# Smaller GpSimd instructions, W2 rounded by ScalarE, and other steps for the softmax groups in a fused window-attention and two-FFN kernel

## The chip, the cores and the metric

One core of a Trainium2 chip runs the kernel; the other cores are idle. The metric is the device time of one execution in microseconds (us), as the median of several runs.

## The reference

```
# x [2, 4096, 192], weight_gen [2, 4096, 8 heads, 7 taps], two FFNs with w_in [192, 2048], w_out [2048, 192]
w   = exp(weight_gen - max);  w = w / (sum(w) + 1e-9)                 # softmax over the 7 taps
att[b, s, h, g] = sum_k w[b, s, h, k] * x_pad[b, s + k, h, g]         # causal window, 6 zeros before
h = att @ w_in1;  y = (h * cos(h)) @ w_out1                           # FFN 1
h = y @ w_in2;    out = max(0.01 h, h) @ w_out2                       # FFN 2
```
All in float32, 8192 tokens of width 192.

## The kernel before

**Tiles.** Each of the 128 partitions holds 64 consecutive tokens, cut into C = 16 chunks of J = 4; a chunk is 512 tokens. VectorE makes the attention of a chunk from 7 products (`tap`, line 282) and sums of them (`add`, line 288) in `prods`, TensorE transposes it, and both FFNs work on hidden rows x 512 tokens. The hidden dimension of 2048 is 8 units of 256 rows. To keep float32 accuracy every operand is split in a rounded part (`_hi`) and the rest (`_lo = value - hi`), and products are made of the pairs. Operands of 192 rows are split into 128 (`_a`) and 64 (`_b`).

**Iterations and steps.** Iteration i has 18 steps and runs FFN 1 of chunk i (steps 0 to 7, units q = 0 to 7) and FFN 2 of chunk i-1 (steps 8, 9, 10, 11, 12, 14, 15, 17, units q = 8 to 15). Step 13 transposes an output (from i = 2 on), step 16 (in iteration 0 step 8) an attention result. Iteration 0 has only FFN 1. Each engine's program is written out by hand in this order and runs strictly in it; semaphores are the only other thing that holds an instruction.

For a unit TensorE first fills a PSUM slot (`slot`, three in turn, by step modulo 3) with the first product and, LAG = 3 units later, adds the second product into `acc_a` and `acc_b` (`both_products`, line 940). Between them:
- FFN 1: ScalarE `whole` (603), VectorE `gate` (774), ScalarE sine (639), VectorE `gate` (788), ScalarE `g_hi` (548, the high part), VectorE `g_lo` (710, the low part).
- FFN 2: ScalarE leaky ReLU into `gate` (607, `first_read`), ScalarE `g_hi` (548), VectorE `g_lo` (710).

`first_read(i, step)` reads the unit of the next step, `pending_high` and `pending_low` treat the unit of the step before. The high part of a unit waits for the sum two units before, and the sum of a unit waits for its low part (`lo_ready`). Steps 13 and 16 hold no unit, so steps 14 and 17 have no pending high or low part. After the sum of unit 7, VectorE and ScalarE copy FFN 1's result out (step 9, in iteration 1 step 0 for chunk 0: `fold`, `mid_b`, `mid_a`), after unit 15 FFN 2's (step 1 of the next iteration: `fold`, `res_b`, `res_a`).

**Attention.** In iterations 1 and later VectorE makes the attention of chunk i+1 in steps 7 to 12 (`ATT_AT`), always after the step's other work. Chunk 0's is made by VectorE before everything else. Chunk 1's is shared: VectorE does the first two products (`ATT_DVE = 2`), GpSimd the next seven instructions, VectorE, held at step 5 of iteration 0 until they are done, the last two sums.

**Split of a chunk.** ScalarE (560, 562, at first also 566 for `x1_up`) makes the high parts from the transposed attention and VectorE (721, 724) the low parts, both at step 15 (in iteration 0 at step 7).

**Softmax groups.** The 64 tokens' weights are five groups, of 2, 1, 3, 5 and 5 chunks. Groups 0 and 1 are made before the first step. Groups 2, 3 and 4 are made at the (iteration, step) of `SOFT_START` (VectorE: maximum, subtraction), `EXP_AT` (ScalarE: table load, exp, table load back to the sine) and `SOFT_END` (VectorE: sum, + 1e-9, reciprocal, product). Each stands at the end of `step_of` (622 for ScalarE, 760 for VectorE), before the step's attention items.

**Weights.** ScalarE rounds W1, and GpSimd makes its low parts (480) and those of the `out` weights (484), four pieces, each after ScalarE's rounding of it (686, `out_high`), which stands before the first read and at the end of steps 0 to 2. After the attention of chunk 1 and the low part of unit 6, GpSimd does the same for W2 by itself: copies and roundings (502, 509, 511, 518) and subtractions (505, 513, 521). TensorE waits for W1's low parts unit by unit in iteration 0 and for W2's at units 8 to 15 of iteration 1. Later GpSimd only copies `x1_up` and `x2_up`, in order behind W2.

Of the kernel before, what the change touches and what calls it, by code (L numbers as in the profile page):

```python
# [55 lines left out]
def window_attention_two_ffn(nc, x, weight_gen, w_in1, w_out1, w_in2, w_out2, out):  # L56
# [96 lines left out]
    with ctx:  # L153
# [118 lines left out]
        def attention(c, engine):  # L272
# [6 lines left out]

            def tap(k, to):  # L280
                w = taps_w[:, c * J * heads:(c + 1) * J * heads, k]
                engine.tensor_tensor(  # L282
                    prods[:, to, :].rearrange("p (r g) -> p r g", g=group),
                    view[:, k * heads:(k + J) * heads, :],
                    w.unsqueeze(2).to_broadcast([P, J * heads, group]), ALU.mult).then_inc(att, 1)

            def add(to, a, b):
                engine.tensor_tensor(prods[:, to, :], prods[:, a, :], prods[:, b, :],  # L288
                                     ALU.add).then_inc(att, 1)
# [27 lines left out]
            def add_pairs():  # L317
                add(slice(0, 2), slice(0, 2), slice(2, 4))
# [31 lines left out]
        W2_PIECES = [slice(n, n + PIECE) for n in range(0, hidden, PIECE)]  # L350
        OUT_PIECES = [slice(f, f + 4) for f in range(0, TILES, 4)]
# [5 lines left out]

        HI_PIECES = [slice(a * UNIT, b * UNIT) for a, b in ((0, 2), (2, 5), (5, 8))]
        LO_PIECES = [slice(a * UNIT, b * UNIT) for a, b in ((1, 2), (2, 5), (5, 8))]

        def first_lows(cols):
# [6 lines left out]
        SOFT_START, EXP_AT, SOFT_END = [[(1, 9), (2, 14), (3, 14)], [(1, 13), (2, 16), (3, 16)],  # L368
                                        [(1, 15), (3, 9), (4, 9)]]
# [85 lines left out]
        def _(pool):  # L455
# [21 lines left out]
            for n, cols in enumerate(LO_PIECES):  # L477
                pool.wait_ge(w1_hi, 2 * (n + 1))
                for k, (lo, raw, hi) in enumerate(first_lows(cols)):
                    pool.tensor_tensor(lo, raw, hi, ALU.subtract).then_inc(w1_lo, 1)  # L480
            for n, f in enumerate(OUT_PIECES):
                pool.wait_ge(w1_hi, 2 * len(HI_PIECES) + 2 * (n + 1))
                for high, low, raw in out_parts(W1, f):
# [11 lines left out]
            pool.wait_ge(att, ATT_STEPS + ATT_DVE)  # L495
# [4 lines left out]
            pool.wait_ge(w2_loaded[0], 16)  # L500
            for n, cols in enumerate(W2_PIECES):
                pool.tensor_copy(W2.in_a_hi[:, cols], W2.in_a_raw[:, cols])\
                    .then_inc(w2_hi, 1)
                pool.wait_ge(w2_hi, n + 1)
                pool.tensor_tensor(W2.in_a_lo[:, cols], W2.in_a_raw[:, cols],
                                   W2.in_a_hi[:, cols].bitcast(FP32), ALU.subtract).then_inc(w2_lo, 1)
            every = slice(0, hidden)
            pool.wait_ge(w2_loaded[1], 32)
# [195 lines left out]
        def _(dve):  # L704
# [142 lines left out]
            for step in range(STEPS):  # L847
                step_of(0, step)
                if 0 < step < ATT_DVE:
                    first_two[step]()  # L850
# [349 lines left out]
```

## Time and profile before

| | us |
|---|---|
| median of 3 runs (lowest, highest) | 1177.13 (1176.45, 1179.05) |
| the profiled execution | 1180.46 |
| its span | 1178.7 |
| TensorE busy | 1151.8 |
| VectorE busy | 905.8 |
| ScalarE busy | 738.6 |
| GpSimd busy | 94.8 |

The profile is of one execution. PE is TensorE's matrix product, PEld its weight load, DVE VectorE, ACT ScalarE, POOL GpSimd, SP the queue that issues the transfers. A busy time says how long an engine had an instruction under way, not that it was needed then: an idle engine costs nothing unless TensorE, or what TensorE waits for, waits for it. Times of timeline rows are from the start of the span. Instructions of one engine that follow each other overlap by about 0.1 us in them.

### The profile page before, as it was taken

The numbers are of one execution on the slowest core, as the hardware profiler recorded it, in microseconds if no ns is written. First come the engines' busy times: TensorE is split into PE (matmuls) and PEld (weight loads), VectorE is DVE, ScalarE is ACT, GpSimd is POOL, SyncE is SP. The second block draws the span as 40 slices with busy tenths as digits, with TensorE's granted clock in tenths as the row PEclk, the third lists the DMA queues.
The fourth block names the chain that finished last, engine by engine and source line by source line (L and its number), as shares of the span: only waits on it lengthen the run. The fifth ranks groups of instructions, "written<-read, shape, count | busy, mean of one in ns | idle before, by whom it ended". The sixth has DMA issues, their size and how long they took to land.

```text
span 1178.7 us, 23306 instructions
## 1 busy us (share of the span) xinstructions
PE 1151.8 (98%) x10180; PEld 960.2 (81%) x10180; DVE 905.8 (77%) x857; ACT 738.6 (63%) x809; POOL 94.8 (8%) x87
## 2 busy tenths in 40 slices
PE   7879999999999999999999999999999999999998
PEld 5658888887878888888888888888888888888876
DVE  7778798787987869688686978868698786968533
ACT  5657675766847657575665756557575665757544
POOL 4764000000000000000000000000000000000000
PEclk9879999999999999999999999999999999999999
DMA  9400101001010010100001010010101001000000
GB/s 268 144 2 1 34 1 37 12 1 48 1 46 3 1 48 2 48 1 17 32 2 48 2 48 1 1 48 1 48 1 48 2 1 48 1 14 1 9 7 28
DMA packets 15277, 32.68 MB, mean 28 GB/s; under 512 B 5068, under 2 KB 9546, under 8 KB 14920
## 3 DMA queue, kind: packets, MB, share of 16 engines
q1 hardware_dynamic: 15176, 31.19, 8.4%
q8 instruction: 81, 1.33, 0.5%
q14 instruction: 20, 0.16, 0.0%
HBM read 24.89 MB, written 6.29 MB: 26 GB/s over the span
## 4 chain that ended last, share of the span: by engine, by line
PE 90%; DVE 4%; ACT 2%; POOL 2%; issue 1%; ACTq 0%; DVEq 0%; POOLq 0%
PE slot L940 41%; PE acc_a L940 27%; PE acc_b L940 18%; DVE g_lo L710 1%; PE slot L1136 1%; POOL prods L282 1%; DVE gate L774 1%; POOL prods L288 1%; PE acc_b L913 0%; DVE prods L282 0%; PE slot L885 0%; ACT gate L607 0%; ACT L656 0%; ACT whole L603 0%; PE slot L872 0%
## 5 line engine op out<-in xcount | busy, mean ns | idle before, releaser
L940 PE MATMUL acc_a<-g_hi,out_hi_lo 64*128 64x512 f32 x2000 | 698.9, 389 | 0.0
L710 DVE TENSOR_TENSOR g_lo<-gate,g_hi 128x1024 fp32r<-128x1024 f32 x256 | 319.7, 1249 | 115.8 <-ACT g_hi L548 115.2
L940 PEld LDWEIGHTS acc_a<-g_hi,out_hi_lo 64*128 64x128 f32 x2000 | 369.6, 185 | 36.0
L940 PE MATMUL acc_b<-g_hi,out_hi_lo 64*128 64x512 f32 x1000 | 389.8, 390 | 8.9 <-DVE g_lo L710 7.5
L940 PE MATMUL acc_a<-g_lo,out_hi_lo 64*128 64x512 f32 x1000 | 388.1, 388 | 0.0
L940 PE MATMUL acc_b<-g_lo,out_hi_lo 64*128 64x512 f32 x1000 | 387.8, 388 | 0.0
L548 ACT ACTIVATE g_hi<-gate 128x1024 fp32r<-128x1024 f32 x256 | 271.4, 1060 | 104.4 <-PE acc_b L940 82.9
L940 PE MATMUL slot<-x_a_hi,in_a_lo 64*128 64x512 f32 x1024 | 300.8, 395 | 1.6 <-DVE gate L788 1.3
L940 PE MATMUL slot<-x_a_hi,in_a_hi 64*128 64x512 f32 x1024 | 297.2, 388 | 0.0
L940 PE MATMUL slot<-x_a_lo,in_a_hi 64*128 64x512 f32 x1024 | 297.1, 388 | 0.0
L940 PE MATMUL slot<-x_b,in_b_hi 64*128 64x512 f32 x1024 | 296.9, 387 | 0.2 <-DVE x_b L724 0.2
L607 ACT ACTIVATE gate<-slot 128x1024 f32<-128x1024 f32 x128 | 130.9, 1023 | 130.0 <-PE slot L940 94.9
L940 PEld LDWEIGHTS acc_b<-g_hi,out_hi_lo 64*128 64x128 f32 x1000 | 184.8, 185 | 33.8 <-DVE g_lo L710 9.8
L940 PEld LDWEIGHTS acc_a<-g_lo,out_hi_lo 64*128 64x128 f32 x1000 | 185.0, 185 | 17.8
L940 PEld LDWEIGHTS acc_b<-g_lo,out_hi_lo 64*128 64x128 f32 x1000 | 185.0, 185 | 16.4
L774 DVE SCALAR_TENSOR_TENSOR gate<-slot,whole 128x1024 f32<-128x1024 f32 x128 | 156.2, 1220 | 50.3 <-ACT whole L603 49.6
L603 ACT ACTIVATE whole<-slot 128x1024 int32<-128x1024 f32 x128 | 131.0, 1023 | 69.3 <-PE slot L940 69.3
L788 DVE SCALAR_TENSOR_TENSOR gate<-slot,gate 128x1024 f32<-128x1024 f32 x128 | 156.4, 1222 | 6.7 <-ACT gate L639 5.0
L940 PEld LDWEIGHTS slot<-x_a_hi,in_a_lo 64*128 64x128 f32 x1024 | 143.0, 185 | 22.5 <-PE slot L940 2.9
L639 ACT ACTIVATE gate<-gate 128x1024 f32<-128x1024 f32 x128 | 135.5, 1058 | 35.8 <-DVE gate L774 33.2
L940 PEld LDWEIGHTS slot<-x_b,in_b_hi 64*128 64x128 f32 x1024 | 142.5, 185 | 18.9 <-DVE x_b L724 0.5
L940 PEld LDWEIGHTS slot<-x_a_lo,in_a_hi 64*128 64x128 f32 x1024 | 142.5, 185 | 18.6 <-DVE x_a_lo L721 0.2
(87 smaller groups left out, 1058.0 us busy)
## 6 DMA issues: line engine op xcount, KB each, us to landing
x_win<-in_x SPq DMA_DIRECT2D x14, 960.0 KB, 4.7
out<-result SPq DMA_DIRECT2D x16, 384.0 KB, 2.4
out_raw<-in_moe_w_out SPq DMA_DIRECT2D x2, 1024.0 KB, 14.1
taps_w<-in_weight_gen SPq DMA_DIRECT2D x2, 560.0 KB, 8.2
out_raw<-in_moe_w_out SPq DMA_DIRECT2D x2, 512.0 KB, 11.0
in_a_raw<-in_moe_w_in SPq DMA_DIRECT2D x1, 1024.0 KB, 9.0
in_b_raw<-in_moe_w_in SPq DMA_DIRECT2D x2, 512.0 KB, 10.8
in_a_raw<-in_moe_w_in SPq DMA_DIRECT2D x2, 384.0 KB, 6.3
```

Source lines behind the costliest of these rows:

```text
L282: engine.tensor_tensor(prods[:, to, :].rearrange("p (r g) -> p r g", g=group), view[:, k * heads:(k + J) * heads, :], w.unsqueeze(2).to_br ...
L288: engine.tensor_tensor(prods[:, to, :], prods[:, a, :], prods[:, b, :], ALU.add).then_inc(att, 1)
L548: nc.scalar.activation(g_hi[:, q % 2, :], gate[:, q % 2, :], ACT.Copy)\
L603: nc.scalar.activation(whole[:, q % 2, :], slot, ACT.Identity, bias=0.25)\
L607: nc.scalar.activation(gate[:, q % 2, :], slot, ACT.Prelu, alpha=0.01)\
L639: nc.scalar.activation(gate[:, q % 2, :], gate[:, q % 2, :], ACT.Sin, scale=TURN).then_inc(cos_ready, 1)
L710: nc.vector.tensor_tensor(g_lo[:, q % 2, :], gate[:, q % 2, :], g_hi[:, q % 2, :].bitcast(FP32), ALU.subtract)\
L774: nc.vector.scalar_tensor_tensor(gate[:, q % 2, :], slot, 0.25, whole[:, q % 2, :], ALU.add, ALU.subtract)\
L788: nc.vector.scalar_tensor_tensor(gate[:, q % 2, :], slot, RADIANS, gate[:, q % 2, :], ALU.mult, ALU.mult)\
L940: return nc.tensor.matmul(to, w[rows, :], x[rows, :], start=start, stop=stop)
L1136: nc.tensor.matmul(slots[LAG - 1][:, 0, :], g_hi[:, 0, N + k % 2 * P:N + (k % 2 + 1) * P], g_hi[:, 0, 0:N], start=True, stop=True)
```

## The change

GpSimd: products and sums of the attention of chunk 1 are cut in two (384 columns; a sum of two pairs into four instructions); low parts of W1 go by unit (256 and 128 columns), `out` low parts in three instructions of 256 columns, W2's in pieces of 256. Before its part of that attention it waits for the softmax weights, the window and chunk 0's attention, no longer for VectorE's first two products (the first sum still does). It no longer rounds or copies W2.
ScalarE: rounds `out` piece 1 before its first read, too, and pieces 2 and 3 one step sooner each; rounds W2 (`in_a` after step 5 and `in_b` after step 6 of iteration 0, the `out` pieces after steps 8 to 11 of iteration 1); makes its exponentials at (1, 10), (3, 10) and (4, 10).
VectorE: makes its first two products of chunk 1 after steps 1 and 2; starts the softmax groups at (1, 8), (2, 13), (3, 14) and ends them at (1, 13), (3, 13), (4, 13).

```diff
             view = window[:, :, :].rearrange("p t (h g) -> p (t h) g", g=group)
+            parts = 2 if c == 1 and engine is nc.gpsimd else 1
+            cuts = [slice(n * row // parts, (n + 1) * row // parts) for n in range(parts)]
             def tap(k, to):
                 w = taps_w[:, c * J * heads:(c + 1) * J * heads, k]
-                engine.tensor_tensor(
-                    prods[:, to, :].rearrange("p (r g) -> p r g", g=group),
-                    view[:, k * heads:(k + J) * heads, :],
-                    w.unsqueeze(2).to_broadcast([P, J * heads, group]), ALU.mult).then_inc(att, 1)
+                for cols in cuts:
+                    at = slice(cols.start // group, cols.stop // group)
+                    ins = engine.tensor_tensor(
+                        prods[:, to, cols].rearrange("p (r g) -> p r g", g=group),
+                        view[:, k * heads + at.start:k * heads + at.stop, :],
+                        w[:, at].unsqueeze(2).to_broadcast([P, at.stop - at.start, group]), ALU.mult)
+                ins.then_inc(att, 1)
             def add(to, a, b):
-                engine.tensor_tensor(prods[:, to, :], prods[:, a, :], prods[:, b, :],
-                                     ALU.add).then_inc(att, 1)
+                for cols in cuts:
+                    ins = engine.tensor_tensor(prods[:, to, cols], prods[:, a, cols], prods[:, b, cols],
+                                               ALU.add)
+                ins.then_inc(att, 1)
             def start():
...
             def add_pairs():
-                add(slice(0, 2), slice(0, 2), slice(2, 4))
+                if parts == 1:
+                    add(slice(0, 2), slice(0, 2), slice(2, 4))
+                    return
+                for n in range(2):
+                    for cols in cuts:
+                        ins = engine.tensor_tensor(prods[:, n, cols], prods[:, n, cols],
+                                                   prods[:, n + 2, cols], ALU.add)
+                ins.then_inc(att, 1)
             def after(n, then):
...
         W2_PIECES = [slice(n, n + PIECE) for n in range(0, hidden, PIECE)]
+        W2_A, W2_B = 8, 4
         OUT_PIECES = [slice(f, f + 4) for f in range(0, TILES, 4)]
...
                     (w.out[:, f, 0:DA], w.out[:, f, dim + DB:], w.out_raw[:, f, dim + DB:])]
+        def out_low_parts(w, f):
+            last, first = out_parts(w, f)
+            return [last, [t[:, 0:2, :] for t in first], [t[:, 2:4, :] for t in first]]
         HI_PIECES = [slice(a * UNIT, b * UNIT) for a, b in ((0, 2), (2, 5), (5, 8))]
-        LO_PIECES = [slice(a * UNIT, b * UNIT) for a, b in ((1, 2), (2, 5), (5, 8))]
         def first_lows(cols):
...
         SOFT_ROWS = [slice(a * J * heads, b * J * heads) for a, b in SOFT_CHUNKS]
-        SOFT_START, EXP_AT, SOFT_END = [[(1, 9), (2, 14), (3, 14)], [(1, 13), (2, 16), (3, 16)],
-                                        [(1, 15), (3, 9), (4, 9)]]
+        SOFT_START, EXP_AT, SOFT_END = [[(1, 8), (2, 13), (3, 14)], [(1, 10), (3, 10), (4, 10)],
+                                        [(1, 13), (3, 13), (4, 13)]]
+        def piece_of_unit(u):
+            return [n for n, cols in enumerate(HI_PIECES) if cols.start <= u * UNIT < cols.stop][0]
         def softmax_operands(n):
...
             pool.wait_ge(soft, 8)
-            for n, cols in enumerate(LO_PIECES):
-                pool.wait_ge(w1_hi, 2 * (n + 1))
-                for k, (lo, raw, hi) in enumerate(first_lows(cols)):
+            for u in range(1, len(FIRST_UNITS)):
+                pool.wait_ge(w1_hi, 2 * (piece_of_unit(u) + 1))
+                for lo, raw, hi in first_lows(slice(u * UNIT, (u + 1) * UNIT)):
                     pool.tensor_tensor(lo, raw, hi, ALU.subtract).then_inc(w1_lo, 1)
...
                 pool.wait_ge(w1_hi, 2 * len(HI_PIECES) + 2 * (n + 1))
-                for high, low, raw in out_parts(W1, f):
+                for high, low, raw in out_low_parts(W1, f):
                     pool.tensor_tensor(low, raw, high.bitcast(FP32), ALU.subtract)\
...
                 pool.tensor_copy(x2_up[DB:P, :], mid_b[:, :]).then_inc(x2_up_ready, 1)
-            pool.wait_ge(att, ATT_STEPS + ATT_DVE)
+            pool.wait_ge(own_loaded[1], 16)
+            pool.wait_ge(halo_loaded[1], 64)
+            pool.wait_ge(soft, 6)
+            pool.wait_ge(att, ATT_STEPS)
+            pool.wait_ge(filled, 1)
             for instruction in list(attention(1, pool))[ATT_DVE:ATT_POOL]:
...
             pool.wait_ge(lo_ready, unit(0, 6) + 1)
-            pool.wait_ge(w2_loaded[0], 16)
-            for n, cols in enumerate(W2_PIECES):
-                pool.tensor_copy(W2.in_a_hi[:, cols], W2.in_a_raw[:, cols])\
-                    .then_inc(w2_hi, 1)
-                pool.wait_ge(w2_hi, n + 1)
+            for n in range(W2_A):
+                cols = slice(n * hidden // W2_A, (n + 1) * hidden // W2_A)
+                pool.wait_ge(w2_hi, cols.start // PIECE + 1)
                 pool.tensor_tensor(W2.in_a_lo[:, cols], W2.in_a_raw[:, cols],
                                    W2.in_a_hi[:, cols].bitcast(FP32), ALU.subtract).then_inc(w2_lo, 1)
-            every = slice(0, hidden)
-            pool.wait_ge(w2_loaded[1], 32)
-            pool.tensor_copy(b_lows(W2.in_b_lo_raw, every), b_pairs(W2.in_b_raw, every)).then_inc(w2_raw, 1)
-            pool.wait_ge(w2_raw, 1)
-            pool.tensor_copy(W2.in_b_hi[:, :], W2.in_b_raw[:, :]).then_inc(w2_hi, 1)
             pool.wait_ge(w2_hi, len(W2_PIECES) + 1)
-            pool.tensor_tensor(b_lows(W2.in_b_lo, every), b_lows(W2.in_b_lo_raw, every),
-                               b_pairs(W2.in_b_hi, every).bitcast(FP32), ALU.subtract).then_inc(w2_lo, 1)
-            pool.wait_ge(w2_loaded[2], 32)
+            for n in range(W2_B):
+                cols = slice(n * hidden // W2_B, (n + 1) * hidden // W2_B)
+                pool.tensor_tensor(b_lows(W2.in_b_lo, cols), b_lows(W2.in_b_lo_raw, cols),
+                                   b_pairs(W2.in_b_hi, cols).bitcast(FP32), ALU.subtract)\
+                    .then_inc(w2_lo, 1)
             for n, f in enumerate(OUT_PIECES):
-                for high, _, raw in out_parts(W2, f):
-                    pool.tensor_copy(high, raw).then_inc(w2_hi, 1)
-                pool.wait_ge(w2_hi, len(W2_PIECES) + 3 + 2 * n)
-                for high, low, raw in out_parts(W2, f):
-                    pool.tensor_tensor(low, raw, high.bitcast(FP32), ALU.subtract)\
-                        .then_inc(w2_lo, 1)
-            pool.wait_ge(w2_lo, len(W2_PIECES) + 1 + 2 * len(OUT_PIECES))
+                pool.wait_ge(w2_hi, len(W2_PIECES) + 1 + 2 * (n + 1))
+                for high, low, raw in out_low_parts(W2, f):
+                    pool.tensor_tensor(low, raw, high.bitcast(FP32), ALU.subtract).then_inc(w2_lo, 1)
+            pool.wait_ge(w2_lo, W2_A + W2_B + 3 * len(OUT_PIECES))
             up_of_second(1)
...
                     nc.scalar.activation(high, raw, ACT.Copy).then_inc(w1_hi, 1)
+            def second_in_a_high():
+                act.wait_ge(w2_loaded[0], 16)
+                for cols in W2_PIECES:
+                    nc.scalar.activation(W2.in_a_hi[:, cols], W2.in_a_raw[:, cols], ACT.Copy)\
+                        .then_inc(w2_hi, 1)
+            def second_in_b_high():
+                every = slice(0, hidden)
+                act.wait_ge(padded, 4)
+                act.wait_ge(w2_loaded[1], 32)
+                nc.scalar.activation(b_lows(W2.in_b_lo_raw, every), b_pairs(W2.in_b_raw, every), ACT.Copy)\
+                    .then_inc(w2_raw, 1)
+                act.wait_ge(w2_raw, 1)
+                nc.scalar.activation(W2.in_b_hi[:, :], W2.in_b_raw[:, :], ACT.Copy).then_inc(w2_hi, 1)
+            def second_out_high(n):
+                act.wait_ge(w2_loaded[2], 32)
+                for high, _, raw in out_parts(W2, OUT_PIECES[n]):
+                    nc.scalar.activation(high, raw, ACT.Copy).then_inc(w2_hi, 1)
             out_high(0)
+            out_high(1)
             first_read(-1, STEPS - 1)
...
                     step_of(i, step)
-                    if i == 0 and step + 1 < len(OUT_PIECES):
-                        out_high(step + 1)
+                    if i == 0 and step + 2 < len(OUT_PIECES):
+                        out_high(step + 2)
+                    if (i, step) == (0, 5):
+                        second_in_a_high()
+                    if (i, step) == (0, 6):
+                        second_in_b_high()
+                    if i == 1 and 8 <= step < 8 + len(OUT_PIECES):
+                        second_out_high(step - 8)
             for step in range(STEPS + LAG):
...
             first_two = list(attention(1, dve))
-            first_two[0]()
             for step in range(STEPS):
                 step_of(0, step)
-                if 0 < step < ATT_DVE:
-                    first_two[step]()
+                if 0 < step <= ATT_DVE:
+                    first_two[step - 1]()
                 if step == ATT_END:
...
                 if i == 0 and q < 8:
-                    piece = 0 if q < 2 else 1 if q < 5 else 2
-                    pe.wait_ge(w1_hi, 2 * (piece + 1))
+                    pe.wait_ge(w1_hi, 2 * (piece_of_unit(q) + 1))
                     if q == 0:
...
                     else:
-                        pe.wait_ge(w1_lo, 2 * (piece + 1))
+                        pe.wait_ge(w1_lo, 2 * q)
                 if q == 8 and i == 1:
-                    pe.wait_ge(w2_lo, len(W2_PIECES) + 1)
+                    pe.wait_ge(w2_lo, W2_A + W2_B)
             def wait_for_tokens(i, q, term):
...
                 if i == 0 and q % 2 == 0:
-                    pe.wait_ge(w1_out_lo, q + 2)
+                    pe.wait_ge(w1_out_lo, 3 * (q // 2 + 1))
                 if i == 1 and q >= 8 and q % 2 == 0:
-                    pe.wait_ge(w2_lo, len(W2_PIECES) + 1 + q - 8 + 2)
+                    pe.wait_ge(w2_lo, W2_A + W2_B + 3 * ((q - 8) // 2 + 1))
                 if q in (0, 8) and i > 0:
...
```

## Rows read from the trace of the kernel before

**Rows 1.** The page's busy times: engine, busy us, share, instructions.
```profile
PE 1151.8 (98%) x10180; PEld 960.2 (81%) x10180; DVE 905.8 (77%) x857; ACT 738.6 (63%) x809; POOL 94.8 (8%) x87
```

**Rows 2.** The waits, TensorE's: engine, line, releaser: us in total, times, longest.
```profile
PE acc_b L940 <- DVE g_lo L710: 7.5, 5, 2.5
...
PE slot L872 <- DVE prods L288: 4.9, 1, 4.9
...
PE acc_b L940 <- DVE res_b L745: 1.4, 2, 0.7
```

**Rows 3.** Stretches: busy us of each engine, granted clock, DMA share, GB/s.
```profile
84.00:86.00 2.00, 0.40 (x2) 0.40 (x4) 2.00 (x2) 0.38 (x1) 2.00 (x3) 0.79 0.00 0
...
86.00:88.00 2.00, 2.00 (x12) 1.51 (x12) 2.00 (x3) 1.21 (x2) 1.92 (x3) 0.50 0.03 8
```

**Rows 4.** GpSimd's timeline: start us, us, engine, line, operation, [idle before <- releaser].
```profile
20.95 0.73 POOL L480 TENSOR_TENSOR in_a_lo<-in_a_raw,in_a_hi 128x256 fp32r<-128x256 f32 x1 [14.31 <-DVE taps_w L827]
...
21.64 0.46 POOL L480 TENSOR_TENSOR in_b_lo<-in_b_lo_raw,in_b_hi 128x128 fp32r<-128x128 f32 x1
...
43.34 4.04 POOL L282 TENSOR_TENSOR prods<-x_win,taps_w 128x768 f32<-128x768 f32 x2
...
47.45 4.39 POOL L288 TENSOR_TENSOR prods<-prods 128x1536 f32<-128x1536 f32 x1
...
55.92 3.47 POOL L288 TENSOR_TENSOR prods<-prods 128x1536 f32<-128x1536 f32 x1
...
59.47 1.54 POOL L282 TENSOR_TENSOR prods<-x_win,taps_w 128x768 f32<-128x768 f32 x1
...
82.10 2.37 POOL L513 TENSOR_TENSOR in_b_lo<-in_b_lo_raw,in_b_hi 128x1024 fp32r<-128x1024 f32 x1
```

**Rows 5.** VectorE's timeline, 60 to 83 us.
```profile
61.04 1.95 DVE L288 TENSOR_TENSOR prods<-prods 128x768 f32<-128x768 f32 x2 [6.98 <-POOL prods L282]
...
69.69 1.22 DVE L710 TENSOR_TENSOR g_lo<-gate,g_hi 128x1024 fp32r<-128x1024 f32 x1
...
82.37 3.18 DVE L710 TENSOR_TENSOR g_lo<-gate,g_hi 128x1024 fp32r<-128x1024 f32 x1
```

**Rows 6.** ScalarE's timeline, 66 to 68 us.
```profile
66.03 0.59 ACT L560 ACTIVATE x_a_hi<-slot 128x512 fp32r<-128x512 f32 x1
...
67.77 1.06 ACT L548 ACTIVATE g_hi<-gate 128x1024 fp32r<-128x1024 f32 x1
```

**Rows 7.** ScalarE's timeline, the exponentials of iteration 1, and one of iteration 3.
```profile
124.98 1.03 ACT L607 ACTIVATE gate<-slot 128x1024 f32<-128x1024 f32 x1 [1.90 <-DVE g_lo L710]
...
125.91 1.05 ACT L548 ACTIVATE g_hi<-gate 128x1024 fp32r<-128x1024 f32 x1
...
135.69 1.28 ACT L661 ACT_TABLE_LOAD   x1
...
136.98 0.77 ACT L661 ACTIVATE taps_w<-taps_w 128x672 f32<-128x672 f32 x1
...
139.17 1.00 ACT L607 ACTIVATE gate<-slot 128x1024 f32<-128x1024 f32 x1
...
289.47 1.14 ACT L661 ACTIVATE taps_w<-taps_w 128x1120 f32<-128x1120 f32 x1
```

**Rows 8.** TensorE's timeline, four instructions.
```profile
71.88 0.39 PE L940 MATMUL acc_b<-g_hi,out_hi_lo 64*128 64x512 f32 x1
...
129.12 0.39 PE L940 MATMUL slot<-x_a_hi,in_a_lo 64*128 64x512 f32 x2
...
268.65 0.49 PE L940 MATMUL acc_b<-g_hi,out_hi_lo 64*128 64x512 f32 x1 [1.24 <-DVE g_lo L710]
...
285.92 0.39 PE L940 MATMUL slot<-x_a_hi,in_a_lo 64*128 64x512 f32 x2
```

**Rows 9.** VectorE's timeline, iteration 3: softmax end, and the token split.
```profile
262.46 1.30 DVE L816 TENSOR_REDUCE scratch<-taps_w 128x160 f32<-128x1120 f32 x1
...
283.55 0.68 DVE L724 TENSOR_TENSOR x_b<-slot,x_b 64x512 fp32r<-64x512 f32 x1
```

## The prediction, made before the changed kernel had run

> **What bounds the kernel now.** Read the page's busy times first: TensorE is busy for 98% of the span [rows 1], so a change elsewhere is worth only what it takes from, or adds to, TensorE's idle time and to the time at its lower clock. The waits come second. They list what TensorE waited for [rows 2]: 7.5 us in five waits for VectorE's low parts, 4.9 us once for the last sum of the first GpSimd attention, 1.4 us in two waits for `res_b`. The first transfers apart, that is nearly all. Third, the clock by stretches [rows 3]: after TensorE had idled 2.50 us the granted clock is 0.79, then 0.50 (1.2 GHz), and back after 3 us of work. The timelines of GpSimd [rows 4], VectorE [rows 5, 9], ScalarE [rows 6, 7] and TensorE [rows 8] then say what each wait hung on.
>
> **The sum is made against the profiled execution**, 1180.46 us (span 1178.7), which is 3.3 us above the median of the three runs, 1177.13; the difference found is put on both. A step of TensorE with a fill and a sum lasts 4.31 us (129.12 [rows 8] to 133.43); its sum begins 1.14 us after its first fill (1.24 after a transpose).
>
> **1. GpSimd's pieces, up to the end of the first GpSimd attention.** A subtraction of 256 columns took 0.73 us and one of 128 took 0.46 [rows 4], so 2.1 ns a column and about 0.19 fixed, 0.14 of which remains when they follow each other (0.69 from start to start). W1's low parts become 14 instructions instead of 6, and the `out` parts 12 instead of 8. On the other side ScalarE rounds `out` piece 1 before its first read and so each later piece a step sooner, and GpSimd no longer stands idle for them (it did before 31.67, 35.3 and 41.38). Worked through: low parts end at 29.05 us, the four `out` pieces at 39.5 plus 1.1 for the low part that VectorE runs between them, and the attention gets going at 41.5 once VectorE's second tap is through. Before, its start at 43.34 [rows 4] became effective at 44.46, behind a VectorE subtraction. So 3.0 us are gained. Against it: five taps in two (0.7 us) and two adds in four (0.84) add 1.55 us, and a third low part of VectorE (1.1) falls inside. Net 0.3 us earlier; bounds 2.5 earlier (pieces at no fixed cost, no third low part) and 2.5 later (each cut costing the whole 0.19 and a hand-over lost to VectorE each time). TensorE itself gets ahead in this stretch (the first tap no longer stands in front of VectorE's `gate`, though the second `out` rounding now holds ScalarE's first read by 0.9), but it then only waits longer for the attention: worth nothing.
>
> **2. W2 rounded by ScalarE at steps 5 and 6.** The two 1024-column pieces at step 5 (1.9 us) are hidden: ScalarE sat idle 9 us there, VectorE being held by the attention until 61.04 [rows 5]. Those at step 6 are not. ScalarE's 512 columns took 0.59 us and its 1024 took 1.06 [rows 6], 0.9 ns a column; with overlap 1024 and 2176 columns come to 0.98 + 0.05 + 1.93 = 2.95 us. They stand right before the split of token chunk 1, which started at 66.03 with no idle before it [rows 6]; it moves to 69.0. The split's last ScalarE half ends at 70.05, VectorE's two low halves at 71.5, its `gate` at 72.65, its low part of unit 6 (69.69 before [rows 5]) at 73.85. TensorE wanted that at 71.88 [rows 8]: 2.0 us of new idle time (bounds 0, if the order of VectorE's work is not what holds, and 2.95). It may cost TensorE its higher clock for 3.4 us of work, 1.7 us lost; I give that one half: 0.9.
>
> **3. VectorE against GpSimd at 82 us.** VectorE's low part usually takes 1.21 us; the one started at 82.37 took 3.18, because GpSimd's 1024 columns (82.10, 2.37 us [rows 4]) ended at 84.45 and only then did 1.1 us of work pass [rows 5]. TensorE idled 2.50 for it and then ran at 1.2 GHz for 3 us, 1.5 lost [rows 3]. Now the wait is at most one 256-column piece, 0.7 us: TensorE waits 0.6 to 1.3 us instead of 2.66, so 1.7 saved, and 1.5 of clock: 3.2 us (bounds 1.0 and 4.0). The Trainium skill, SBUF — State Buffer, "SBUF: two separate sides", says the port pair that GpSimd and VectorE share is held for a whole instruction by whichever starts first, for VectorE when it has two SBUF inputs. By that rule smaller pieces shorten the wait, as I take it; if the pair were shared out by bandwidth, piece size would not matter and this term would be near 0.
>
> The opening together: -0.3 + 2.0 + 0.9 - 3.2 = -0.6 us.
>
> **4. The exponentials at step 10.** Before, they stand at steps 13 and 16, whose next step has no high part to compute. At step 10 the next thing in ScalarE's queue is the high part of unit 10, which VectorE's low part and TensorE at step 14 wait for. The block runs 135.69 to 139.17 [rows 7]: 3.48 us with 672 columns (exp 0.77), 3.86 with 1120 (exp 1.14).
> Iteration 1: ScalarE's read of unit 11 (124.98 [rows 7]) comes at 125.6, since the `out` rounding of step 9 (0.93) pushes the high part before it. Block from 126.6 to 130.1; `out` rounding of step 10 to 131.05; high part (125.91 before [rows 7]) to 132.1; low part, with at most one GpSimd piece in its way, to 133.6. TensorE's step 14 starts at 129.12 [rows 8], and its sum needs it at 130.26: 3.3 us of idle time. The exp's old price goes (0.27). A gap of this size cost the clock at 83 us; 1.5. Together +3.0 and +1.5.
> Iteration 3: with the softmax end gone from step 9 (it began at 262.46 [rows 9] and made TensorE wait 1.24 [rows 8]) the read of unit 11 comes at 265.65, the block ends at 270.54, the low part at 272.86; TensorE wants it at 272.17: 0.7. VectorE, which from 261.13 to 285.5 went from one instruction to the next without idle time, now has 1.0 + 3.45 us of it waiting for highs, and its work is not less: softmax end (4.05) and softmax start (2.7) both stand before the split at step 15. That was done by 284.23 [rows 9] for TensorE's fill at 285.92 [rows 8]; now it ends at 288.7 for a fill due at 285.2. x_a_lo, x_b and the low part behind them cost 2.35 + 0.5 + 0.7 = 3.6 us, and about 1.5 of clock.
> Iteration 4: no softmax start there: 0.7 + 0.8 = 1.5 us instead of 1.28.
> Removed besides: the two waits for `res_b` behind the exponentials of step 16, 1.4 [rows 2]; and 1.24 + 1.28 of step 9, part of the 7.5 [rows 2].
> Sum: 3.3 - 0.27 + 0.7 + 3.6 + 1.5 - 1.4 - 2.52 = +4.9, clock +3.0. Bounds: -4.2 (all three blocks free) and +11 (each gap twice at the low clock).
> In this order the `out` low parts on GpSimd come from 117.4 on, 2.1 us a piece; TensorE wants the first at 121.6, so they are in time by 1 us, nothing if late by less. `x2_up` for chunk 1 is not wanted before iteration 2.
>
> Total: -0.6 + 4.9 + 3.0 = +7.3, so 1187.8 for a profiled execution, 1184.4 as a median.
>
> **A rule that speaks against the change.** The table load took 1.28 us [rows 7], and starts 0.02 after the activation before it has ended; exp follows at once. The Trainium skill, ScalarE: Activation LUTs, "What ACT_TABLE_LOAD costs", adds a drain of about 1.38 us to each load, about 2.66 in all. By that the block would be 2.8 us longer and each of the three gaps as much: about 1192. The rows have the whole block without it; I keep them and give the rule 0.02.
>
> **Rivals.**
> *Faster (0.15).* ScalarE's slack swallows the block. It idled 1.90 and 1.82 us before its reads of units 11 and 12 and 4.3 us in iteration 3; this decides if high part 10 begins by 128.0 instead of 131.05. Then only the removals count, -4.2, and the opening -0.6 to -3: 1170 to 1173. Against: the block is 3.5 to 3.9 us long, engines keep their order, and the `out` rounding stands behind it.
> *No change (0.2).* The gaps come but the clock does not fall in them, and the opening gains 3 us since GpSimd's small pieces leave VectorE free and step 6 is hidden: +4.9 - 3 = +2, 1175 to 1179.5. For: a gap of 1.24 left the clock alone. Against: one of 2.50 did not.
> *The opening goes wrong (0.08).* The cuts cost GpSimd 2.5 us, step 6 costs 2.95 and the clock: 1190 to 1193.
> *The forecast (0.55)*, 1180 to 1190; the drain 0.02.
>
> About 2.4 us, 0.2%, is what a measurement can tell from no change. Slower than that is the forecast, the bad opening and the drain, 0.65; same 0.2; faster 0.15. The range for 8 in 10 reaches from 1173 to 1190.5.
>
> **What would show it.** TensorE idle for about 3 us at step 14 of iteration 1 (near 130 us), with ScalarE's table loads just before; a wait for `x_b` or `x_a_lo` of 2 to 3 us at the start of iteration 4; 2 us near 72 us behind `in_b_hi` on ScalarE; no wait above 1.3 us near 82; no `res_b` waits; lower clock near each large gap. If TensorE has no wait at step 14, part 4 is wrong and with it the sign. If the attention ends more than 2.5 us off 61, part 1 is.

## The result: 10 us slower, and the profile after

| | before | changed |
|---|---|---|
| median, us | 1176.82 (4 runs, 1176.45 to 1179.05) | 1187.07 (4 runs, 1186.19 to 1194.80) |
| ratio | | 1.0098, 95% interval 1.0054 to 1.0142 |
| profiled execution (span), us | 1180.46 (1178.7) | 1187.24 (1185.5) |

The four runs of before are the three of the table above and one more.

It is 1.0% slower, as forecast (1184.4, range 1173 to 1190.5). The two profiled executions differ by 6.8 us, where the sum said 7.3; the medians differ by 10.25. The 3.5 between the two is a finding of its own (e5).

The page's busy times and the waits of TensorE after (engine, line, releaser: us in total, times, longest), which answer to [rows 1] and [rows 2]:

```profile
PE 1154.8 (97%) x10180; PEld 955.1 (81%) x10180; DVE 903.1 (76%) x857; ACT 747.0 (63%) x821; POOL 94.7 (8%) x111
...
PE acc_b L987 <- DVE g_lo L758: 9.6, 8, 3.2
...
PE slot L919 <- DVE prods L296: 4.6, 1, 4.6
PE slot L987 <- DVE x_a_lo L769: 2.2, 2, 1.8
...
PE slot L987 <- DVE x_b L772: 0.6, 3, 0.2
PE slot L987 <- ACT x_a_hi L581: 0.5, 1, 0.5
```

The waits for `res_b` are gone. `g_lo` has eight waits instead of five and a longest of 3.2 us; the token split (`x_a_hi`, `x_a_lo`, `x_b`) is new.

*Iteration 1.* ScalarE's timeline, then TensorE's, then the stretches (busy us of each engine, granted clock, DMA share, GB/s):

```profile
126.31 1.28 ACT L682 ACT_TABLE_LOAD   x1
127.61 0.77 ACT L682 ACTIVATE taps_w<-taps_w 128x672 f32<-128x672 f32 x1
...
129.79 0.92 ACT L727 ACTIVATE out_hi_lo<-out_raw 128x256 fp32r<-128x256 f32 x2
130.62 1.04 ACT L569 ACTIVATE g_hi<-gate 128x1024 fp32r<-128x1024 f32 x1
```
```profile
133.33 0.79 PE L987 MATMUL acc_b<-g_hi,out_hi_lo 64*128 64x512 f32 x1 [3.22 <-DVE g_lo L758]
```
```profile
133.00:136.00 3.00, 2.67 (x12) 2.17 (x14) 2.97 (x3) 2.63 (x4) 1.57 (x2) 0.50 0.03 5
136.00:139.00 3.00, 3.00 (x16) 2.33 (x14) 3.00 (x3) 0.17 (x1) 3.00 (x3) 0.50 0.00 0
139.00:142.00 3.00, 3.00 (x29) 2.50 (x26) 2.93 (x4) 1.98 (x2) 1.16 (x1) 1.00 0.46 110
```

The high part of unit 10, at 125.91 before [rows 7], stands behind the exponentials and a rounding and starts at 130.62; TensorE idles 3.22 us. The clock falls to 1.2 GHz (0.50 of full speed) about 1 us before the gap ends and stays there to 139 us, almost 7 us in all, and 5.7 of them are TensorE's work.

*Iteration 3*, VectorE's timeline, then TensorE's:

```profile
276.12 1.23 DVE L758 TENSOR_TENSOR g_lo<-gate,g_hi 128x1024 fp32r<-128x1024 f32 x1 [3.42 <-ACT g_hi L569]
...
285.04 1.31 DVE L864 TENSOR_REDUCE scratch<-taps_w 128x160 f32<-128x1120 f32 x1
...
292.40 0.68 DVE L772 TENSOR_TENSOR x_b<-slot,x_b 64x512 fp32r<-64x512 f32 x1
```
```profile
277.40 0.49 PE L987 MATMUL acc_b<-g_hi,out_hi_lo 64*128 64x512 f32 x1 [0.82 <-DVE g_lo L758]
...
292.43 0.50 PE L987 MATMUL slot<-x_a_lo,in_a_hi 64*128 64x512 f32 x2 [1.78 <-DVE x_a_lo L769]
```

VectorE stands 3.42 us waiting for a high part and then does all its softmax work before the split, which ends at 293.1 (284.2 before [rows 9]).

*Opening*, ScalarE's timeline, then TensorE's, GpSimd's and VectorE's (for [rows 6], [rows 8], [rows 4] and [rows 5]):

```profile
65.12 1.05 ACT L719 ACTIVATE in_b_lo_raw<-in_b_raw 128x1024 f32<-128x1024 f32 x1
66.20 2.02 ACT L722 ACTIVATE in_b_hi<-in_b_raw 128x2176 fp32r<-128x2176 f32 x1
68.13 0.57 ACT L581 ACTIVATE x_a_hi<-slot 128x512 fp32r<-128x512 f32 x1
```
```profile
73.06 0.50 PE L987 MATMUL acc_b<-g_hi,out_hi_lo 64*128 64x512 f32 x1 [1.66 <-DVE g_lo L758]
```
```profile
58.42 1.68 POOL L288 TENSOR_TENSOR prods<-x_win,taps_w 128x384 f32<-128x384 f32 x2
```
```profile
85.30 1.22 DVE L758 TENSOR_TENSOR g_lo<-gate,g_hi 128x1024 fp32r<-128x1024 f32 x1
```

### The profile page after: what moved, and what is told of

It reads as the page before. It is cut to its first block, busy times and chain, and to the rows that moved or that the text cites. A ratio compares the mean times of both kernels' runs of the same rounds, so it can differ in the third digit from the quotient of the medians.

```text
span 1185.5 us, 23345 instructions
## 1 busy us (share of the span) xinstructions
PE 1154.8 (97%) x10180; PEld 955.1 (81%) x10180; DVE 903.1 (76%) x857; ACT 747.0 (63%) x821; POOL 94.7 (8%) x111
## 3 DMA queue, kind: packets, MB, share of 16 engines
q8 instruction: 81, 1.33, 0.5%
## 4 chain that ended last, share of the span: by engine, by line
PE 87%; DVE 6%; POOL 3%; ACT 3%; issue 1%; DMA 0%; ACTq 0%; POOLq 0%
PE slot L987 40%; PE acc_a L987 27%; PE acc_b L987 18%; DVE g_lo L758 1%; DVE prods L296 1%; POOL prods L288 1%; DVE prods L288 1%; POOL out_hi_lo L509 1%; POOL prods L332 1%; ACT g_hi L569 0%; ACT gate L628 0%; POOL in_a_lo L505 0%; ACT L677 0%; ACT L682 0%; PE slot L932 0%
## 5 line engine op out<-in xcount | busy, mean ns | idle before, releaser
L758 DVE TENSOR_TENSOR g_lo<-gate,g_hi 128x1024 fp32r<-128x1024 f32 x256 | 316.4, 1236 | 125.7 <-ACT g_hi L569 125.2
```

What stands on the lines that cost most here:

```text
L758: nc.vector.tensor_tensor(g_lo[:, q % 2, :], gate[:, q % 2, :], g_hi[:, q % 2, :].bitcast(FP32), ALU.subtract)\
```

## The experiments

All medians below stand against the kernel before on the same chip: 1176.92 us for e1 to e4, 1177.1 for e5 to e8, 1176.93 for e9 to e12.

**e1: the old softmax steps.** The opening and the rounding remain.
```diff
-        SOFT_START, EXP_AT, SOFT_END = [[(1, 8), (2, 13), (3, 14)], [(1, 10), (3, 10), (4, 10)],
-                                        [(1, 13), (3, 13), (4, 13)]]
+        SOFT_START, EXP_AT, SOFT_END = [[(1, 9), (2, 14), (3, 14)], [(1, 13), (2, 16), (3, 16)],
+                                        [(1, 15), (3, 9), (4, 9)]]
```


> The changed kernel with the three softmax lists of before (exponentials at (1,13), (2,16), (3,16), ends at (1,15), (3,9), (4,9)). Theory A (the exponentials at step 10 and the full VectorE queue behind them cost the time, the opening is worth little): TensorE's waits of 3.2 us at step 14 of iteration 1, and of 0.8, 1.8 and 0.8 in iteration 3, are gone; the waits of 1.24 for g_lo and 0.7 for res_b, twice each, are back; about 1177 us, within 2 us of the kernel before. Rival B (the rounding of W2 on ScalarE, above all the out pieces at steps 8 to 11 of iteration 1 with GpSimd behind them, costs the time): the wait at step 14 of iteration 1 stays at over 1.5 us, and 1182 us or more.

Measured 1182.72, ratio 1.0037 (1.0023 to 1.0051): the waits of 3.2, 0.8 and 1.8 went and the old ones came back, as A said, but 5.8 us remained, which it did not say. Against the trace of e5 (the kernel before once more, below) TensorE loses 3.1 us of it up to 100 us and 2.8 in iteration 1. TensorE, then VectorE, at the end of iteration 1:

```profile
135.72 0.49 PE L987 MATMUL acc_b<-g_hi,out_hi_lo 64*128 64x512 f32 x1 [0.69 <-DVE g_lo L758]
139.63 0.47 PE L987 MATMUL acc_a<-g_hi,out_hi_lo 64*128 64x512 f32 x1 [1.34 <-DVE prods L296]
```
```profile
135.59 1.48 DVE L288 TENSOR_TENSOR prods<-x_win,taps_w 128x768 f32<-128x768 f32 x1
137.11 2.37 DVE L296 TENSOR_TENSOR prods<-prods 128x768 f32<-128x768 f32 x2
```

In the trace of before the same product takes 0.95 us and the two sums 1.95. So B holds for a part: GpSimd's `out` pieces, moved to steps 8 to 11 of iteration 1, meet VectorE's attention of chunk 2. In the changed kernel's own trace no wait for it shows; part 4 below says what covers it.

**e2: the new softmax steps alone**, in the kernel before (the diff above, the other way round).


> The kernel before with only the three softmax lists of the change. Theory A: TensorE waits about 2 us at step 14 of iteration 1 (the block alone, without the out roundings of 0.93 us at steps 9 and 10 in front of the high part), and as in the changed kernel in iterations 3 and 4; 1181 to 1186 us. Rival B: the lists alone cost under 2 us, 1177 to 1179.

Measured 1180.66, ratio 1.0028 (1.0012 to 1.0043): 3.7 us slower, 0.3 short of A's range. The wait in iteration 1 is 0.9 us, not 2; the 1.8 and the 0.8 of iterations 3 and 4 are as in the changed kernel. Without the roundings behind it the block is not what costs 3 us there. The two together (5.7 us in iteration 1 of the changed kernel) cost more than each alone (0.9 here, 2.8 in e1).

**e3: `in_b` rounded after step 5.**
```diff
                     if (i, step) == (0, 5):
                         second_in_a_high()
-                    if (i, step) == (0, 6):
                         second_in_b_high()
```


> The changed kernel with the rounding of W2's in_b moved from after step 6 to after step 5 of iteration 0, where ScalarE sits idle for 6.9 us. Theory A: the split of token chunk 1 starts 2.9 us earlier, TensorE's waits of 0.5, 0.4, 0.2 and 1.7 us near 70 us go, 3 us or so faster than the changed kernel, 1.5 more if the lower clock near 75 us goes too: 1182 to 1184. Rival (the order of VectorE's work holds it anyway): no more than 1 us faster.

Measured 1184.27: 2.8 us faster than the changed kernel. The waits for the split at 70 us are gone, and from there to iteration 4 TensorE's first products come 3.2 us earlier than in the changed kernel's trace. The medians alone, of five and of four runs, would leave the size open.

**e4: no exponentials for groups 2 to 4.**
```diff
-                    exponentials(2 + EXP_AT.index((i, step)))
-                    load_sine()
+                    n = 2 + EXP_AT.index((i, step))
+                    act.wait_ge(soft, 6 * n + 2)
+                    nc.scalar.activation(spare[:, :], ident[0:1, 0:1], ACT.Copy).then_inc(exp_ready, 1)
```


> The changed kernel without the exponentials of groups 2, 3 and 4 and their table loads (a copy of one element stands for each, so the attention of chunks 3 to 15 is of weights that are not exponentiated); everything on VectorE is kept. Theory A: at step 14 of iteration 1 the wait falls from 3.2 us to 0.5 or less, at step 14 of iterations 3 and 4 to 0, VectorE has no idle 3.4 us in iteration 3 and the fill of iteration 4 waits no more than 0.5; about 1178. Rival C (VectorE's softmax work at steps 13 and 14 delays the split by itself, whatever ScalarE does): the wait for x_a_lo at the start of iteration 4 stays above 1 us.

Measured 1178.93: 8 us faster than the changed kernel with the same work on VectorE. The wait for `x_a_lo` at the start of iteration 4 is gone, so C falls: VectorE's softmax work fits as long as ScalarE does not make it stand. The waits of e1 at the end of iteration 1 appear here too (`prods` 1.3 us).

**e5: the kernel before once more.**


> The kernel before, unchanged, profiled once more. In the trace of before VectorE's low part at 82.37 us came 0.27 us behind the start of a GpSimd subtraction of 1024 columns and took 3.18 us. In the run of the new lists alone, with the same opening, it came 0.18 us ahead of it, took 1.23 us, and that subtraction took 3.33. Theory D (whichever of the two starts first goes first, and the rest of the opening is the same): if the low part starts first here, it takes 1.2 us, TensorE waits 0.5 us there, the clock does not fall again and the span is 3 us shorter, about 1175. Rival: it takes 3 us again.

1176.92, span 1175.1, 3.6 less than the trace of before. GpSimd's and VectorE's timelines in e5, then in e2, whose opening is the same code:

```profile
82.16 3.50 POOL L513 TENSOR_TENSOR in_b_lo<-in_b_lo_raw,in_b_hi 128x1024 fp32r<-128x1024 f32 x1
```
```profile
82.17 1.23 DVE L710 TENSOR_TENSOR g_lo<-gate,g_hi 128x1024 fp32r<-128x1024 f32 x1
```
```profile
82.62 3.33 POOL L513 TENSOR_TENSOR in_b_lo<-in_b_lo_raw,in_b_hi 128x1024 fp32r<-128x1024 f32 x1
```
```profile
82.44 1.23 DVE L710 TENSOR_TENSOR g_lo<-gate,g_hi 128x1024 fp32r<-128x1024 f32 x1
```

In the trace of before GpSimd had started 0.27 us ahead and VectorE took 3.18 [rows 4, 5]. Here they start together, VectorE goes first and GpSimd takes 3.50. One goes through at full speed, the other stands. In e12, whose opening is the same code too, the low part comes first again (81.90 against 82.10) and takes 1.23. So of four traces of this opening three show this order, and the one on which the prediction was built the other. The order is worth 3.3 us: TensorE's first products are 0.20 us ahead of the trace of before until that instruction and 3.53 ahead from 89 us to the end.

**e6: GpSimd's W2 work cut** to 256 or 272 columns, in the kernel before.
```diff
-                pool.tensor_copy(W2.in_a_hi[:, cols], W2.in_a_raw[:, cols])\
-                    .then_inc(w2_hi, 1)
+                cuts = [slice(c, c + 256) for c in range(cols.start, cols.stop, 256)]
+                for c in cuts:
+                    ins = pool.tensor_copy(W2.in_a_hi[:, c], W2.in_a_raw[:, c])
+                ins.then_inc(w2_hi, 1)
...
```


> The kernel before with GpSimd's work on W2's in_a and in_b cut into instructions of 256 or 272 columns (it still rounds them itself). Theory D: from 71 to 90 us no low part of VectorE takes more than 2.0 us, TensorE waits 0.5 to 1.3 us near 83, the median stays that of the kernel before within 1 us, since there the low part mostly starts first. Rival (the shared path is divided by bandwidth): the low parts there take as long as before, 2 us and more.

Measured 1177.27, ratio 0.9998 (0.9986 to 1.0010). VectorE's timeline:

```profile
73.65 1.75 DVE L720 TENSOR_TENSOR g_lo<-gate,g_hi 128x1024 fp32r<-128x1024 f32 x1 [1.13 <-ACT g_hi L558]
81.96 1.48 DVE L720 TENSOR_TENSOR g_lo<-gate,g_hi 128x1024 fp32r<-128x1024 f32 x1
```

No low part from 71 to 90 us takes over 1.75, against 3.18 and 2.32 in the trace of before and 2.33 in e5. The median stays. The ten runs lie between 1176.9 and 1178.3, where 4 of the 23 of the kernel before beside them lie between 1179.4 and 1183.1. That small pieces buy an even time is not shown by that: ten runs are few, and e8 and e9 below, whose pieces are small as well, have two late runs of twelve each, 8 to 9 us above their medians.

**e7: the attention on GpSimd uncut** (`parts = 1` in the changed kernel).


> The changed kernel with the attention of chunk 1 on GpSimd uncut (768 and 1536 columns). Part 1 of the prediction: the cuts cost GpSimd 1.5 us, so its last product ends 1.5 us earlier, less what VectorE's low parts wait longer; 0 to 1.5 us faster than the changed kernel, 1185.5 to 1187. Rival (small pieces free VectorE, and that is worth more): slower than the changed kernel.

Measured 1185.75, 1.3 us faster than the changed kernel; with four runs of each, from 1183.5 to 1188.3 here, the medians do not settle that. GpSimd's timeline in e7, its last product of the attention, with the wait for VectorE inside it (the same product took 1.54 in the trace of before [rows 4]):

```profile
55.85 2.41 POOL L288 TENSOR_TENSOR prods<-x_win,taps_w 128x768 f32<-128x768 f32 x1
```

It ends at 58.26 instead of 60.10, 1.8 us earlier. The starts of this attention vary by up to 1.8 us between traces whose code is the same up to there (38.88 in e7, 39.90 in the changed kernel, 40.64 in e9), the ends less: in the seven traces with the cuts it ends between 59.99 and 60.76, in the two without (e7, e11) at 58.26 and 58.49. So the cuts cost 1.5 to 2.5 us.

**e8: all of W2 rounded after step 5**, the softmax steps of before.
```diff
                     if (i, step) == (0, 5):
                         second_in_a_high()
+                        second_in_b_high()
+                        for n in range(len(OUT_PIECES)):
+                            second_out_high(n)
-                    if (i, step) == (0, 6):
-                        second_in_b_high()
-                    if i == 1 and 8 <= step < 8 + len(OUT_PIECES):
-                        second_out_high(step - 8)
```


> The changed kernel with the softmax lists of before and with all of ScalarE's rounding of W2, the out pieces too, after step 5 of iteration 0. In e1 TensorE waited 1.3 us for the attention and 0.7 for low parts at the end of iteration 1, where VectorE's products and sums took up to 1.49 and 2.37 us beside GpSimd's out pieces. Theory E (GpSimd's out pieces at steps 8 to 11 of iteration 1 slow VectorE's attention of chunk 2, and the rounding at step 6 delays the split): both waits go, and the 2.8 us near 70; 1176 to 1178. Rival (the GpSimd pieces cost the same wherever they stand): 1179 or more.

Measured 1175.86, ratio 0.9999 (0.9980 to 1.0017), 6.9 us faster than e1: both waits and those at 70 us are gone. E holds, for the two moves together; e3 has the first alone, the second was not run by itself.

**e9 to e12: groups 3 and 4 spread out.** e9 is e8 with
```diff
-        SOFT_START, EXP_AT, SOFT_END = [[(1, 9), (2, 14), (3, 14)], [(1, 13), (2, 16), (3, 16)],
-                                        [(1, 15), (3, 9), (4, 9)]]
+        SOFT_START, EXP_AT, SOFT_END = [[(1, 9), (2, 14), (4, 14)], [(1, 13), (3, 8), (5, 8)],
+                                        [(1, 15), (4, 8), (6, 8)]]
...
+                if (i, step) in EXP_AT and step == 8:
+                    exponentials(2 + EXP_AT.index((i, step)))
+                    load_sine()
                 first_read(i, step)
-                if (i, step) in EXP_AT:
+                if (i, step) in EXP_AT and step != 8:
                     exponentials(2 + EXP_AT.index((i, step)))
                     load_sine()
```
e10 leaves the exponentials behind `first_read`, e11 is e9 with `parts = 1`, e12 is the kernel before with e9's lists.


> e8 (W2 rounded after step 5) with groups 3 and 4 spread over more iterations: exponentials at (3,8) and (5,8), placed before that step's first read, where ScalarE waits 2.28 us for the fill; starts at (2,14) and (4,14), ends at (4,8) and (6,8), where VectorE waits 2.2 us for the high part; group 2 as in the kernel before. Theory A (what counts is what the instructions queued behind a block are wanted for, and when): the block of 3.9 us delays the high part of unit 8 by 1.6 to 1.7 us only, which has about 3 us, the end of 4.05 us delays the low part of unit 8 by 1.8, which has 3; no wait for g_lo or res_b in iterations 3 to 6; 3.9 us faster than e8: about 1172. Rival: each block costs about 1 us wherever it stands, as the lists of before did; 1175 or more.

> As e9, but the exponentials at (3,8) and (5,8) stand behind the step's first read, as everywhere else. Theory A: the block can't use the 2.28 us before the read, the high part of unit 8 comes 3.9 us later than in the kernel before instead of 1.6, and TensorE waits for its low part at step 11 by 0.7 to 1.0 us, in iterations 3 and 5; 1.5 to 2 us slower than e9. Rival: no difference.

> As e9, with the attention of chunk 1 on GpSimd uncut. In e7 the last GpSimd product ended 1.8 us earlier than in the changed kernel. Theory: the attention is what TensorE waits for in the opening, so about 1 to 1.8 us faster than e9, about 1170.5. Rival: ScalarE's 8.6 us of rounding after step 5 now ends later than the attention, and nothing is gained.

> The kernel before with only the softmax placement of e9. Theory A: the two waits for res_b (0.7 each) and the two for g_lo (1.24, 1.28) go, the 0.27 of group 2 stays: 3.9 us faster than before, 1173. Rival: 1175 or more.

| | median, us | ratio to before (95%) |
|---|---|---|
| e9 | 1173.57 | 0.9978 (0.9960 to 0.9995) |
| e10 | 1180.85 | 1.0029 (1.0014 to 1.0044) |
| e11 | 1179.29 | 1.0005 (0.9979 to 1.0030) |
| e12 | 1174.85 | 0.9985 (0.9971 to 0.9999) |

ScalarE's timeline in e9 and in e10, and e10's wait:

```profile
248.64 1.28 ACT L685 ACT_TABLE_LOAD   x1
...
252.50 1.00 ACT L628 ACTIVATE gate<-slot 128x1024 f32<-128x1024 f32 x1
253.41 1.04 ACT L569 ACTIVATE g_hi<-gate 128x1024 fp32r<-128x1024 f32 x1
```
```profile
252.39 1.03 ACT L628 ACTIVATE gate<-slot 128x1024 f32<-128x1024 f32 x1 [2.28 <-PE slot L986]
253.43 1.28 ACT L682 ACT_TABLE_LOAD   x1
...
257.29 1.04 ACT L569 ACTIVATE g_hi<-gate 128x1024 fp32r<-128x1024 f32 x1
```
```profile
PE acc_b L986 <- DVE mid_b L783: 6.0, 4, 2.6
```

The same block, one instruction earlier, is 7.3 us between the medians of e9 and e10. In the two traces the blocks cost TensorE 6.4 us, 4.0 the first and 2.4 the second; another 1.5 lies in the opening, whose code is the same in both. Before the read the block fills the 2.28 us in which ScalarE waits for the slot; behind it it delays the high part, VectorE's low part and, in VectorE's queue behind that, `mid_b`, for which TensorE then waits 2.6 us twice. That it would be `mid_b` and not the low part, and four times as much as put, I had not expected. e9 has four waits for `mid_b` too, 1.2 us in all (0.19 behind each block, 0.43 at each softmax end): it gained 2.3 on e8, not 3.9. e12 gained 2.1, where 3.9 was expected: the old waits are gone from its trace, the same four for `mid_b` (1.3 us) are there. e11 missed: its best run (1172.46) is e9's (1172.61), but seven of its twelve lie at 1179 or above, against two of e9's. In its trace VectorE's low part after the attention waits 1.33 us for a high part that starts at 61.87, behind the 8.6 us of rounding, as the rival said; why so many runs are late is open.

e9 beats both kernels: 3.4 us faster than before (0.2%, with an interval that ends just short of no change), about 13 than the changed one.

## Why the prediction was right

Against its own profiled execution, by the shift of TensorE's instructions between the two traces (its transposes of the attention of chunk 1 for part 1, its first products for the others):

| term | forecast, us | measured, us |
|---|---|---|
| 1, cuts and order up to the attention | -0.3 | -0.9 |
| 2, `in_b` at step 6, with clock | +2.9 | +3.9 |
| 3, VectorE against GpSimd at 82 | -3.2 | -3.3 |
| 4, iteration 1, with clock | +4.5 | +5.7 |
| 4, the rest | +3.4 | +1.4 |
| sum | +7.3 | +6.8 |

That the sum comes within 0.5 us is in part luck: parts 2 and 4 in iteration 1 cost 2.2 us more than put, and the rest of part 4 cost 2.0 less.

*Part 1.* GpSimd's attention began at 39.90, where the working had 41.5, and ended 0.9 us earlier than before (58.42 + 1.68 against 59.47 + 1.54 [rows 4]); by e7 and e11 the cuts cost 1.5 to 2.5 us, where the working had 1.55. *Part 2* went as worked out, 0.9 us earlier throughout: the split started at 68.13, the low part of unit 6 ended at 73.0, and e3 gives 2.8 us back (3.2 between the traces). The fall of the clock, put at one half, did come (granted clock 0.52 from 74 to 77 us), which is most of what the term was short by.

*Part 3* was read rightly from the trace and still misled. The low part takes 1.22 us at 85.30 and TensorE waits 0.5, so the gain from that trace is there. But e5, e2 and e12 show that the order in the trace of before is not the usual one. In the usual order there is nothing to gain, and this term is 0 on the median: the forecast's other terms add up to +10.5, and the medians differ by 10.25. The traces say the same: against e5 instead of the trace of before, the changed kernel's span is 10.4 us longer, and its part 3 is 0.0. That is why 1184.4 is 2.7 short. The step that failed is "the difference found is put on both". Of the 28 runs of the kernel before beside e1 to e4, 21 lie at 1177.5 or below and seven from 1179.0 to 1183.0; the profiled 1180.46 belongs to the late ones. That they are all late by this order is not shown, since one such trace was kept.

*Part 4.* Iteration 1: the idle time was 3.22 for a forecast of 3.3, but the clock stayed low for nearly 7 us, not 3 as at 86 us, and took 2.9, not 1.5. The low clock also covered a cost that the prediction did not have: its working of the `out` low parts on GpSimd looked only at TensorE's own wait for them, not at VectorE's attention of chunk 2 beside them, 2.8 us in e1. e7 shows it uncovered, with the same gap but the clock at 1.00 from 128 to 143 us; TensorE's timeline, then stretches (columns as above):

```profile
131.74 0.50 PE L987 MATMUL acc_b<-g_hi,out_hi_lo 64*128 64x512 f32 x1 [3.22 <-DVE g_lo L758]
...
140.52 0.46 PE L987 MATMUL acc_a<-g_hi,out_hi_lo 64*128 64x512 f32 x1 [1.35 <-DVE prods L296]
```

```profile
134.00:137.00 3.00, 2.73 (x26) 1.95 (x24) 3.00 (x3) 1.99 (x3) 3.00 (x2) 1.00 0.00 0
137.00:140.00 3.00, 2.18 (x20) 1.46 (x16) 2.93 (x3) 0.68 (x1) 1.57 (x2) 1.00 0.34 61
```

TensorE waits 1.35 us more there, and is only 0.5 us better off over iteration 1 than with the low clock. The high part's place behind the block and a rounding was right: e4 (no block) and e2 (no rounding) each remove most of the gap. Iteration 3 and the start of iteration 4: waits of 0.82, 1.78, 0.21 and 0.52, forecast 0.7, 2.35, 0.5 and 0.7; the clock did not fall in this execution, for which 1.5 had been put. In e3 it did fall at the same gap (below). Iteration 4 and the start of 5: 0.84 and 0.47, forecast 0.7 and 0.8. The removals (0.7 twice, 1.24 and 1.25, for which the prediction has 1.28) came as read.

*Rivals.* ScalarE's slack did not swallow the block; the opening alone was not the cause: against e5 it costs 3.1 us, everything but the softmax steps 5.8 (e1), the softmax steps alone 3.7 (e2); the table load's drain does not show: the next instruction starts 1.30 us after the load's start, and the whole block took 3.5 and 3.9 us, as the rows had it.

## What to carry to other kernels

Price a block inserted in an in-order queue by what stands right behind it and when that is wanted, not by the idle share of its engine: the same exponentials cost TensorE a wait of 0.2 us one instruction before ScalarE's own wait, and 2.6 us, once with the clock on top, one instruction behind it. Work moved to another engine takes its dependents along; the `out` pieces hurt where their second half, on GpSimd, met VectorE's busiest steps. Before a term is built on a collision in one trace, ask how close the race was: a start 0.27 us ahead went with 3.3 us here, and a second profile of the same kernel could have shown it.

## What the runs showed of the hardware that I had not expected

Two subtractions of GpSimd and VectorE that meet within 0.3 us do not slow each other evenly; one runs at full speed and the other stands (2.37 and 3.18 us in the trace of before, 3.50 and 1.23 in e5), and at the near tie of e5 (82.16 and 82.17) VectorE went first. The Trainium skill, SBUF — State Buffer, "SBUF: two separate sides", has the pair go to whichever starts first; the traces of before, e2, e5 and e12 agree but for that tie.

Pieces of 256 columns shorten the single wait (1.75 us for 2.33 in e6), yet tax VectorE more often: beside a stream of them its product took 1.48 us for 0.95 and two sums 2.37 for 1.95 (e1).

The same gap can cost the clock or not, and no run here shows what decides it. The 3.22 us of iteration 1 cost it in the changed kernel and in e3, and did not in e7. Busy us, granted clock, DMA share and GB/s at the start of iteration 4 in e3 and in the changed kernel; TensorE waited 1.78 us for `x_a_lo` in both:

```profile
288.00:291.00 3.00, 1.66 (x6) 0.69 (x6) 2.94 (x4) 0.14 (x1) 0.00 (x0) 0.75 0.00 0
291.00:294.00 3.00, 2.96 (x16) 2.25 (x16) 1.27 (x2) 1.02 (x1) 0.00 (x0) 0.50 0.02 5
```
```profile
291.00:294.00 3.00, 1.24 (x6) 0.49 (x6) 2.94 (x4) 0.35 (x1) 0.00 (x0) 1.00 0.00 0
294.00:297.00 3.00, 2.60 (x22) 2.16 (x24) 1.48 (x2) 1.03 (x1) 0.00 (x0) 1.00 0.00 0
```

In e3 the fall to 1.2 GHz costs 2.4 us: it was 3.2 us ahead of the changed kernel's trace before and is 0.8 ahead at 300 us. That is most of the reason why its profiled execution is as long as the changed kernel's though its median is 2.8 us shorter. e10 has both in one trace, at its two waits of 2.59 us, which end at 261.29 and at 406.72 (columns as above):

```profile
261.00:264.00 3.00, 2.71 (x16) 2.57 (x18) 3.00 (x4) 0.65 (x1) 0.00 (x0) 0.68 0.00 0
264.00:267.00 3.00, 3.00 (x23) 2.82 (x22) 1.66 (x2) 1.57 (x2) 0.00 (x0) 0.75 0.00 0
...
403.00:406.00 3.00, 1.12 (x10) 0.68 (x7) 2.15 (x3) 2.12 (x3) 0.00 (x0) 1.00 0.00 0
406.00:409.00 3.00, 2.28 (x20) 2.18 (x22) 3.00 (x4) 1.08 (x2) 0.00 (x0) 1.00 0.00 0
```

Against e9 the first costs TensorE 4.0 us, the second 2.4.
